# Every other pair's denominator in the last two tiles on GpSimd, with a new order of the engines there

## The edit

In the last two tiles the denominator of every pair with an even number goes to GpSimd. For its two units ScalarE writes |h| without a factor, waits until that is written, and makes `b1*|h| + b0` of it in place of the square; GpSimd multiplies the two to `b1*h*h + b0*|h|`. The reciprocal root waits for both engines' denominators. The order of TensorE's units in the last quarters, and of ScalarE's and VectorE's operations there, is another.

```diff
+LATE = 2
...
-TAIL_QUARTER = "111222ab2bXbbYaa"
+TAIL_QUARTER = "a1112222bbabaXbY"
...
+    LATE_PAIR = (NCH - LATE) * F2 // 2
...
+        def late(p):
+            return p >= LATE_PAIR and p % 2 == 0
+
+        def late_until(p):
+
+            return max((p - LATE_PAIR) // 2 + 1, 0)
...
                 wait(act, s_g, n // 2 - 3)
-                nc.scalar.activation(den(n), h, ACT.Abs, scale=coef[:, 6:7])
-                nc.scalar.activation(sqr(n), h, ACT.Square).then_inc(s_abs, 1)
+                if late(n // 2):
+                    nc.scalar.activation(den(n), h, ACT.Abs).then_inc(s_late_abs, 1)
+                    act.wait_ge(s_late_abs, 2 * late_until(n // 2) - 1 + n % 2)
+                    nc.scalar.activation(sqr(n), den(n), ACT.Identity, scale=coef[:, 7:8],
+                                         bias=coef[:, 6:7]).then_inc(s_abs, 1)
+                else:
+                    nc.scalar.activation(den(n), h, ACT.Abs, scale=coef[:, 6:7])
+                    nc.scalar.activation(sqr(n), h, ACT.Square).then_inc(s_abs, 1)
...
-                act.wait_ge(s_q, 2 * q + 2)
+                act.wait_ge(s_q, 2 * q + 2 - late_until(2 * q + 1))
+                wait(act, s_late_q, late_until(2 * q + 1))
...
             for k in range(LAST, NK):
                 m, n, q = 3 * k, 4 * (k - OFF2), k - OFF2
                 if k >= LAST + 1:
+                    hidden(n - 2)
+                if k >= LAST + 1:
                     hidden(n - 1)
+                if k >= LAST + 1 and k % 4 == 1:
+                    y_copy((k - 1) // 4 - 1)
                 if k >= LAST + 1 and k % 4 == 1:
                     y_high((k - 1) // 4 - 1)
                 if k >= LAST + 1:
                     rsqrt(q - 1)
                 sigmoid(m)
+                if (k - OFF2) % 4 == 2:
+                    z_copy((k - OFF2 - 2) // 4 - 1)
                 sigmoid(m + 1)
                 rsqrt_squared(q - 1)
                 sigmoid(m + 2)
-                if (k - OFF2) % 4 == 2:
-                    z_copy((k - OFF2 - 2) // 4 - 1)
                 hidden(n)
                 hidden(n + 1)
-                if k % 4 == 0:
-                    y_copy(k // 4 - 1)
-                hidden(n + 2)
...
             def denominator(p):
-                if not 0 <= p < N2 // 2:
+                if not 0 <= p < N2 // 2 or late(p):
...
             for k in range(LAST, NK):
                 m, n, p = 3 * k, 4 * (k - OFF2), 2 * (k - OFF2)
-                if k >= LAST + 1:
-                    quotient(p - 4)
-                if k >= LAST + 1 and k % 4 == 0:
-                    y_turn(k // 4 - 1)
                 gated(m)
                 quotient(p - 3)
                 gated(m + 1)
                 newton_product(p - 2)
+                gated(m + 2)
                 newton_product(p - 1)
-                gated(m + 2)
                 reciprocal(p - 2)
                 quadratic(n)
-                if k >= LAST + 1 and k % 4 == 3 and k > 3:
-                    x_turn(k // 4 + 1)
-                reciprocal(p - 1)
                 quadratic(n + 1)
                 cubic(n)
-                denominator(p)
+                cubic(n + 1)
+                if k >= LAST + 2 and k % 4 == 1:
+                    y_turn((k - 1) // 4 - 1)
+                reciprocal(p - 1)
                 denominator(p + 1)
-                cubic(n + 1)
                 quadratic(n + 2)
                 quadratic(n + 3)
                 cubic(n + 2)
                 if k % 4 == 0:
                     y_low(k // 4 - 1)
                 cubic(n + 3)
+                quotient(p - 2)
...
+            for p in range(LATE_PAIR, N2 // 2, 2):
+                pool.wait_ge(s_abs, 2 * p + 2)
+                nc.gpsimd.tensor_tensor(den(2 * p, 2), den(2 * p, 2), sqr(2 * p, 2), ALU.mult).then_inc(s_late_q, 1)
```

More of the change, by code:

```diff
@@ L56, in moe_kernel @@
     N1, N2 = NCH * F1, NCH * F2
+    LATE_PAIR = (NCH - LATE) * F2 // 2
+    assert LATE_PAIR % 2 == 0
     assert K == 7
@@ L240, in moe_kernel @@
         s_q = sem("denominator_ready")
+        s_late_q = sem("late_denominator_ready")
+        s_late_abs = sem("late_abs_ready")
         s_rs = sem("rsqrt_ready")
```

## The computation

```python
def _moe_ref(x, w_gate, w_val, w_out):          # 192 -> 1536 -> 192, after a causal mix over 7 tokens
    gate = 1.0 / (1.0 + np.exp(-(x @ w_gate)))
    val = x @ w_val
    return (gate * val @ w_out).astype(np.float32)

def _moe2_ref(x, w_in, w_out, a, b):            # 192 -> 2048 -> 192
    h = x @ w_in
    h2 = h * h
    h3 = h2 * h
    P = a[0] + a[1] * h + a[2] * h2 + a[3] * h3
    Q = 1.0 + np.abs(b[0]) * np.abs(h) + np.abs(b[1]) * h2
    g = P / (Q + 1e-06)
    return (g @ w_out).astype(np.float32)
```

## Baseline

| what | value |
|---|---|
| time, median of 3 runs | 1373.71 us (1372.4 to 1373.85) |
| the profiled execution: its own time / its span | 1373.08 us / 1371.3 us |
| TensorE busy in the span | 1336.1 us (97%) |
| VectorE busy | 1237.2 us (90%) |
| ScalarE busy | 1064.6 us (78%) |
| GpSimd busy | 354.2 us (26%) |
| GpSimd's addition of 128x768 (L729), 90 of them | mean 2133 ns |
| mean granted TensorE clock | 0.995 |

### One profiled run, no edit

How to read it: one execution, slowest core, us unless ns; L and a number is a source line. 1 busy time by engine, 2 the same in 40 slices (tenths; PEclk the granted TensorE clock), 3 DMA queues, 4 the chain that set the end, 5 groups by cost and what they waited for, 6 DMA issues and landing times.

```text
span 1371.3 us, 18851 instructions
## 1 busy us (share of the span) xinstructions
PE 1336.1 (97%) x7068; PEld 1210.4 (88%) x7068; DVE 1237.2 (90%) x1537; ACT 1064.6 (78%) x1428; POOL 354.2 (26%) x204
## 2 busy tenths in 40 slices
PE   6999999999999999999999999999999999999977
PEld 5889899889889899899899899899999998998966
DVE  7778989999989999899999999999998998889998
ACT  3487887787788788787887888788787878778976
POOL 0343232232224224132332323223132331200000
PEclk9999999999999999999999999999999999999989
DMA  9200201102121020211102121120211102001000
GB/s 252 69 33 16 65 16 57 42 0 72 27 71 28 14 74 11 71 28 56 43 1 71 28 71 28 31 68 1 70 28 56 39 4 67 20 12 28 12 9 18
DMA packets 46587, 58.49 MB, mean 43 GB/s; under 512 B 5024, under 2 KB 34210, under 8 KB 46496
## 3 DMA queue, kind: packets, MB, share of 16 engines
q1 hardware_dynamic: 46432, 57.29, 14.5%
q0 software_dynamic: 64, 0.00, 0.0%
HBM read 39.18 MB, written 16.52 MB: 41 GB/s over the span
## 4 chain that ended last, share of the span: by engine, by line
PE 90%; DVE 6%; ACT 1%; issue 1%; DMA 1%; SPq 1%; DVEq 0%; ACTq 0%
PE ring L409 50%; PE acc L438 39%; DVE work L874 1%; DVE work L897 1%; DVE work L888 1%; DVE work L867 1%; DVE work L861 1%; PE ring L487 1%; DVE work L881 1%; DVE u L855 0%; DMA window<-in_x_dram 0%; SPq L324 0%; DVE work L779 0%; ACT work L602 0%; ACT work L592 0%
## 5 line engine op out<-in xcount | busy, mean ns | idle before, releaser
L438 PE MATMUL acc<-out_w,work 128*128 128x192 f32 x2048 | 366.2, 327 | 5.0 <-DVE work L897 4.7
L438 PEld LDWEIGHTS acc<-out_w,work 128*128 128x128 f32 x2048 | 340.8, 191 | 10.4 <-DVE work L897 5.2
L409 PE MATMUL ring<-yt,in_w 128*128 128x512 f32 (+1 forms) x1360 | 336.0, 386 | 8.2 <-DMA yt<-ys 7.0
L592 ACT ACTIVATE work<-ring,coef 128x512 f32<-128x512 f32 (+1 forms) x272 | 181.5, 667 | 192.0 <-PE ring L409 190.5
L409 PEld LDWEIGHTS ring<-yt,in_w 128*128 128x128 f32 x1360 | 246.5, 190 | 52.7 <-issue 7.5
L438 PE MATMUL acc<-out_w,u 128*128 128x192 f32 x1536 | 282.7, 326 | 3.3 <-DVE u L855 3.2
L729 POOL TENSOR_TENSOR mixed<-mixed,prod 128x768 f32<-128x768 f32 (+1 forms) x90 | 192.0, 2133 | 329.2 <-DVE work L881 322.8
L438 PEld LDWEIGHTS acc<-out_w,u 128*128 128x128 f32 x1536 | 255.7, 190 | 10.1 <-DVE u L855 4.3
L409 PE MATMUL ring<-xt,gate_w 128*128 128x512 f32 (+1 forms) x1020 | 262.8, 388 | 1.8 <-DVE val_w L796 0.8
L409 PE MATMUL ring<-xt,val_w 128*128 128x512 f32 (+1 forms) x1020 | 252.0, 377 | 0.0
L409 PEld LDWEIGHTS ring<-xt,val_w 128*128 128x128 f32 x1020 | 185.3, 189 | 35.3
(11 more groups left out here) (65 smaller groups left out, 854.9 us busy)
## 6 DMA issues: line engine op xcount, KB each, us to landing
window<-in_x_dram SPq DMA_DIRECT2D x14, 960.0 KB, 5.2
out_dram<-zsb SPq DMA_DIRECT2D x15, 384.0 KB, 2.5
x_turned<-blocks SPq DMA_DIRECT2D x52, 96.0 KB, 2.0
y_turned<-y_stage SPq DMA_DIRECT2D x52, 96.0 KB, 1.9
xt<-x_turned SPq DMA_DIRECT2D x13, 256.0 KB, 2.9
xt<-x_turned SPq DMA_DIRECT2D x26, 128.0 KB, 3.1
yt<-y_turned SPq DMA_DIRECT2D x13, 256.0 KB, 3.0
yt<-y_turned SPq DMA_DIRECT2D x26, 128.0 KB, 3.0
```

The source lines that it names most:

```text
L409: last = nc.tensor.matmul(dst, wt[:, c], xs[:, 0:n], start=at == 0, stop=at == 4)
L438: last = nc.tensor.matmul(dst, src[:, n * P:(n + 1) * P], w[:, i, :], start=i == 0 and n % 2 == 0, stop=i == last_i and n % 2 == 1, skip_g ...
L592: nc.scalar.activation(den(n), h, ACT.Abs, scale=coef[:, 6:7])
```

## Expected

The prediction took TensorE to bound the kernel until about 1316 us, with gains only at the turn of the last tile's y and in the last tile: 1373.7 - 1.1 - 0.9 = 1371.7 us, range 1367.5 to 1375.0.

## Measured

The kernel needs nearly the same time, 0.25% less.

| | before | after |
|---|---|---|
| time, median | 1373.97 us (1372.4 to 1374.79, 14 runs) | 1370.32 us (1369.29 to 1370.88, 14 runs) |
| ratio | | 0.9975, 95% interval 0.9968 to 0.9982 |
| profiled execution: own time / span | 1373.08 / 1371.3 us | 1370.31 / 1368.5 us |

The change saves about 3.7 us (interval: 2.5 to 4.4 us).

A forecast was written before the change was run, and what follows sets the result against it.

The forecast's parts named there:

- The outcome with the best chance: Whole kernel: time within 0.2% of the kernel before, chance 0.49; faster by over 0.2% had 0.38, slower 0.13.
- The turn of y gives 1.1 us of the 2.4: Last tile's y: TensorE's 2.4 us wait for a VectorE cubic goes, but ScalarE's later y copy leaves 1.1 us gain.
- Nothing is to be won in tile 15, since TensorE is full there: Until about 1316 us TensorE is busy all the time, so lightening VectorE there can win little.
- 0.9 us in the last tile's quarters, 0.3 us in each of three: Last, half-wide tile: VectorE's quarter shrinks about 0.7 us, ScalarE's grows 0.5 us; 0.3 us gained per quarter over three.
- ScalarE's chain becomes the limit of the last tile: Last tile: hidden units, denominator, reciprocal root and square set the pace, using up ScalarE's 2.7 us wait for denominators.
- Behind the last root nothing changes: After the last tile's quarters: the last four pairs' products keep their length, so no gain was counted.
- The slower outcome: GpSimd slows VectorE, 1376 us: ScalarE pays 0.5 us in each of eight quarters for nothing and GpSimd slows VectorE; about 1376 us, slower chance 0.13.

## Looking back

### Why the prediction was right, and what it had wrong

The change saves 3.7 us because two parts need each other: VectorE has fewer denominators to make, and its order is rebuilt around GpSimd's multiplication. With the new orders but all denominators on VectorE the kernel took 1374.34 us (0.9 us more than before, which is not clear of the noise); with GpSimd making every other denominator in the old orders it took 1377.84 us (4.4 us more); with both, 3.7 us less. In the traces 2.46 us of this lie ahead of the last tile's first product, since VectorE is earlier at the work of y's turn: the subtraction that the second half of the spreading DMA needs starts at 1319.66 us instead of 1321.35. TensorE's and ScalarE's new orders are not needed: with GpSimd's denominators and VectorE's new order alone the kernel took 1369.92 us. In the old order a reciprocal fell beside GpSimd's multiplication and took 3.30 us instead of 1.22:

```profile
1284.71 2.38 POOL L1075 TENSOR_TENSOR work<-work 128x1024 f32<-128x1024 f32 x1 [13.86 <-ACT work L609]
1284.88 3.30 DVE L909 SCALAR_TENSOR_TENSOR work<-work 128x1024 f32<-128x1024 f32 x1
```

In the changed kernel, in the same quarter, two quadratics and two cubics (L883 and L889), which read PSUM, stand beside it, and the reciprocal (L910) starts at 1286.39 us, when GpSimd has ended (1286.22 us), and keeps its 1.22 us:

```profile
1283.85 2.37 POOL L1072 TENSOR_TENSOR work<-work 128x1024 f32<-128x1024 f32 x1 [12.93 <-ACT work L609]
...
1284.47 0.69 DVE L883 TENSOR_TENSOR work<-ring,work 128x512 f32<-128x512 f32 x1 [0.31 <-ACT work L615]
...
1285.08 1.40 DVE L889 SCALAR_TENSOR_TENSOR work<-work,coef,ring 128x512 f32<-128x512 f32 x2
...
1286.39 1.22 DVE L910 SCALAR_TENSOR_TENSOR work<-work 128x1024 f32<-128x1024 f32 x1
```

With GpSimd's multiplication cut to 8 columns the kernel in the old orders took 1372.17 us instead of 1377.84, and the changed kernel 1370.11 instead of 1370.32. So the block costs 5.7 us in the old order and nothing that these runs resolve in the new one. It is not the whole difference between the orders: from 1372.17 us, with the multiplication cut in the old order, to 1369.92 us, with all of it in VectorE's new order, another 2.25 us go (ratios 0.9990 and 0.9974, whose intervals just overlap). They are the order's own, and it gives them only to a VectorE with fewer denominators; with all of them VectorE's new order alone took 1373.56 us, no gain. The Trainium skill, "SBUF — State Buffer", section "Who interferes with whom", says that a VectorE instruction with two SBUF inputs contends with a GpSimd instruction that reads SBUF, and that the order of issue decides which of the two is held up. The traces agree: a reciprocal that began 0.17 us after a multiplication took 3.30 us instead of 1.22, and a multiplication that began 0.23 us after a reciprocal took 3.21 us instead of 2.38.

Point by point:

- **1371.7 us, faster by 2.0 us, range 1367.5 to 1375.** Measured 1370.32 us. Direction and range held; 1.6 us of gain were missing. The outcome with the best chance (0.49, within 0.2%) did not come: the change is 0.25% faster (interval 0.18 to 0.32%). That the sum came near is in part luck, since its two terms were off in opposite directions: 1.1 us at the turn was 2.46, 0.9 us in the last tile was a loss of 0.58, and behind it 0.89 us came that stood at nothing.
- **The turn of y gives 1.1 us of the 2.4.** It gave 2.46 us (the last tile's first product at 1324.18 us instead of 1326.64). The place was right and the size wrong: ScalarE was said to arrive 1.3 us late after tile 15. In fact its dearer units (2.0 us from one to the next instead of 1.7, so 0.3 us each, near the 0.25 estimated) were absorbed: before, its fourth unit of a quarter began at 1270.34 us, as TensorE's fourth input product, behind output products, ended, and now that product comes earlier, so that four units took 7.47 us before and 7.60 after. The root of 1304.50 us came at 1304.75. Only 0.44 us came back at the start of the last tile when the dear form was taken away.
- **Nothing is to be won in tile 15, since TensorE is full there.** This step failed. VectorE's new order alone removed the cubic's wait but left the start of the last tile at 1326.28 us, since VectorE reached the subtraction that the spreading DMA needs only after both denominators, and that DMA was waited for 8.6 us instead of 7.0. With the new orders and the offload in the last tile alone the kernel took 1372.48 us, 0.5 us under the kernel before on the same chip; the offload in tile 15 brought 2.3 us at the start of the last tile (1326.44 to 1324.18 us). A full TensorE says nothing of the backlog that the other engines carry into the first gap behind it.
- **0.9 us in the last tile's quarters, 0.3 us in each of three.** These three gained 0.70 us: 8.35, 8.13 and 7.54 us instead of 8.82, 7.95 and 7.95; the output copy, now ahead of the squaring, lies in the 8.13. But the first quarter, for which the prediction had no term, lost 1.28 us (8.79 us instead of 7.51), so that together they lost 0.58 us (32.23 to 32.81 us from the first product to the last root). In it two dearer units cost 0.58 us (2.73 us from the first to the third unit, 2.15 before), and ScalarE waited 1.86 us for an output product, where it had waited 0.78 and 0.55. That the output products now stand behind four input products is not enough for this: with TensorE's new order alone the quarter took 7.48 us, and ScalarE waited 1.08 us. TensorE's clock differs too: it stood at 0.50 for 6 us behind the last tile's first product in the changed kernel and for 3.4 us with TensorE's new order alone. How much of the 1.28 us is the clock was not tested.
- **ScalarE's chain becomes the limit of the last tile.** Right: with the old form of its operations (and so other denominators) the last root came 2.67 us earlier and the kernel took 1367.95 us (ratio 0.9960 for 0.9975, with intervals that overlap). Not all of the 2.67 us need be ScalarE's: in that trace TensorE's clock was back at 1.00 about 3 us after the last tile's first product, in the changed kernel after 6 us.
- **Behind the last root nothing changes.** Wrong by 0.89 us in the traces. TensorE's granted clock is one half of it; first the busy time by stretch of the kernel before (PEclk stands third from the end):

```profile
1360.00:1362.00 2.00, 0.61 (x2) 0.61 (x3) 2.00 (x5) 1.08 (x2) 0.00 (x0) 0.83 0.00 0
1362.00:1364.00 2.00, 2.00 (x8) 2.00 (x7) 2.00 (x4) 0.00 (x0) 0.00 (x0) 0.50 0.00 0
```

and of the changed kernel:

```profile
1358.00:1360.00 2.00, 0.88 (x5) 0.88 (x6) 2.00 (x5) 1.20 (x2) 0.00 (x0) 1.00 0.00 0
1360.00:1362.00 2.00, 1.99 (x13) 1.69 (x11) 2.00 (x4) 0.00 (x0) 0.00 (x0) 1.00 0.00 0
```

  Before, TensorE idled 4.49 us and then ran at 0.50, its level of 1.2 GHz; after, it idled 2.95 us and stayed at full clock (2.4 GHz). The last 32 products took 7.11 us before and 6.61 us after with a wait inside, 0.50 us of the 0.89. That half goes by where a dip of the clock fell, and is luck as far as these runs show: the changed kernel had its dip from 1351 to 1354 us, ahead of the last root. With one output product moved earlier in the last tile's first quarter, and the same last quarters, TensorE had no dip there, idled 4.54 us, ran at 0.50 behind the root and took 7.15 us for the same 32 products. The other 0.39 us is the shorter way from the root to the first product, 2.13 us instead of 2.52, which VectorE's new order alone gave too.
- **The slower outcome: GpSimd slows VectorE, 1376 us.** The mechanism is real and its price larger than named: 1377.84 us where the orders were left as they were. ScalarE's price, the other half of that rival, is not what made it: with the multiplication cut to 8 columns and ScalarE's work unchanged, that kernel took 1372.17 us. The prediction gave a slower kernel 13% without asking which VectorE operations would stand beside GpSimd in the new order, which is what decides it.

### What to carry to other kernels

Work moved from VectorE to GpSimd cost VectorE nothing here where the operations beside it had one input in SBUF and one in PSUM, and 1.6 to 2.1 us each time in tile 15 where a reciprocal with two inputs in SBUF stood there. So look up in the order what will stand beside the moved work before pricing it, and move PSUM readers there. Test a reorder and an offload together as well as apart: here the offload alone lost, the orders alone gained nothing, and both together won. When a stretch is bound by one full engine, still ask what backlog the others carry to its end, for that is paid at the next gap.

### What the runs showed of the hardware

- A VectorE operation with two SBUF inputs and a GpSimd multiplication held each other up: the reciprocal took 3.30 us instead of 1.22 when it began 0.17 us after GpSimd, and GpSimd took 3.21 us instead of 2.38 when it began 0.23 us after a reciprocal. When two such VectorE operations followed without a gap, GpSimd had to let both pass (3.61 us). VectorE's operations with one PSUM input kept their length beside GpSimd (1.40 us for two cubics, as without it).
- A ScalarE unit whose denominator GpSimd makes cost 0.3 us more. The wait for its own Abs is little of it: the step from the Abs to the next operation took 0.64 us for 0.58. The operation that replaced the Square took 0.82 us (an Identity with factor and bias from SBUF), the Square 0.59.
- TensorE's clock fell to 0.50 (1.2 GHz) after an idle stretch of 4.49 us in the kernel before, and stayed at 1.00 (2.4 GHz) after 2.95 us in the changed kernel. The time idled does not decide alone: in the kernel before the clock was still 1.00 at 1361 us, 4.1 us into its stretch, and with the new orders and all denominators on VectorE it was down to a mean of 0.57 in the microsecond from 1361 us, 2.3 us into a stretch. The changed kernel also shows 0.50 from 1351 to 1354 us, behind two microseconds in which TensorE was busy for only 0.26 and 0.47 us. Why one dip came and the other did not was not tested.
- The dips show in the times: of the changed kernel's 14 executions the two with a mean clock of 0.996 took 1369.29 and 1369.60 us, the six with 0.994 took 1370.19 to 1370.88 us.
